# Channel MLP as two passes with the pre-activations in DRAM, the first pass as seven block products, low-rank update ahead of both

## What was changed

The last pair's stage is replaced by `tail_steps`: 44 slots, in which for all 36 tiles x is loaded, split, multiplied into z, then x is loaded again, the low-rank product is added to it (u), u is stored to DRAM, transposed, and the transpose stored to DRAM too. Slots 0 to 17 go among the spatial product, 18 to 26 among the output product, 27 to 43 behind it. The weights are split and summed in quads of 2 x 128 hidden channels, and each batch's transposed u is loaded again and split into seven operands. Pass one takes each of 8 batches x 8 quads as a 2 x 2 block product made of seven products instead of eight (the Winograd form of Strassen's scheme): each of the seven is 6 matmuls of 128x288. Its results are put together by ScalarE copies and VectorE adds and stored to DRAM (c_d). Pass two goes over nine groups of 512 tokens: it loads the pre-activations, applies relu and the split, multiplies by w_ch2, and adds u, which it loads again. The loops of this part are unrolled.

```diff
-def last_pair_steps():
-
-    z = [s for n in range(T) for s in ((("zsplit", (0, n)), ("z", (0, n - 1))) if n else (("zsplit", (0, 0)),))] + [("z", (0, T - 1))]
-    z.insert(12, ("w_ch1", 0))
-    z.insert(18, ("w_ch1", 1))
-    ut = [("ut", (0, c)) for c in range(KC)]
-    rest = [("w_ch1", 2), ut[0], ("w_ch1", 3), ut[1], ("w_ch2", 0), ut[2], ut[3]]
-    return U + spread(SPATIAL, z) + Y[:3] + spread(Y[3:-1], rest) + Y[-1:]
-
-
+U_TILES = [0, 1, 2, 3, 8, 4, 5, 6, 7]
 Z_TILES = [8, 0, 1, 2, 3, 4, 5, 6, 7]
-
-
-def group_steps(g6):
-
-    steps = []
-    if g6 == 0:
-        steps.append(("ch1", (g6, 0)))
-    for f in range(FC):
-        if g6 % NG == NG - 1 and f < T:
-            steps.append(("zsplit", (g6 // NG + 1, f)))
-        if f + 1 < FC:
-            steps.append(("ch1", (g6, f + 1)))
-        elif g6 + 1 < 2 * NG:
-            steps.append(("ch1", (g6 + 1, 0)))
-        if g6 % NG == NG - 1 and 0 < f <= T:
-            steps.append(("z", (g6 // NG + 1, f - 1)))
-        if 10 < f < 11 + KC:
-            steps.append(("ut", (g6 + 1, f - 11)))
-        steps.append(("ch2", (g6, f)))
-    steps.append(("out", g6))
-    return steps
+Y_LAST = [0, 8, 1, 2, 3, 4, 5, 6, 7]
+NT = T * PAIRS
+NQ = FC // 2
+HB = S // 2
+QUADS = B * NQ
+W11, W12, W22, S1, S2, S3, S4 = range(7)
+X11, X21, X22, T1, T2, T3, T4 = range(7)
+PRODUCT = {1: (W11, X11), 2: (W12, X21), 3: (S4, X22), 4: (W22, T4), 5: (S1, T1), 6: (S2, T2), 7: (S3, T3)}
+def low_slots(first, last):
+    out = []
+    for s in range(first, last):
+        slot = [(step, s - lag) for step, lag in (("zsplit", 0), ("z", 1), ("lr", 7), ("turn_u", 8)) if 0 <= s - lag < NT]
+        out.append(slot)
+    return out
+def tail_steps():
+    spatial = SPATIAL + [("gate", NS - 1)]
+    y = [("y_last", n) for n in range(T)]
+    with_y = low_slots(18, 27)
+    for at, prep in ((8, ("cw", 1)), (5, ("cw", 0)), (3, ("ub", 0))):
+        with_y.insert(at, [prep])
+    after = low_slots(27, NT + 8)
+    after.insert(14, [("cw", 3)])
+    after.insert(9, [("cw", 2)])
+    return U + [("rem", 0)] + spread(spatial, low_slots(0, 18)) + spread(y, with_y) + [s for slot in after for s in slot]
...
+        c1r = put("c1r", [P, 2, KC, 2, P], F32, place["wi_h"])
+        xg = put("xg", [P, 6, DM], F32, end["c1r"])
+        ustage = put("ustage", [P, 3, KC, P], F32, end["xg"])
+        z_sb = put("z_sb", [P, 2, DM], F32R, end["ustage"])
+        ub1 = put("ub1", [P, 7, 2, 2, HB], F32R, place["wi_h"])
+        ub1_raw = put("ub1_raw", [P, 7, 2, 2, HB], F32, place["ub1"])
+        assert end["z_sb"] <= end["ub1"]
+        ub0 = put("ub0", [P, 7, 2, 2, HB], F32R, end["ub1"])
+        ub0_raw = put("ub0_raw", [P, 7, 2, 2, HB], F32, place["ub0"])
+        ub, ub_raw = [ub0, ub1], [ub0_raw, ub1_raw]
+        ur = put("ur", [P, KC, 2, HB], F32, end["ub0"])
+        assert end["ur"] <= end["stack"]
+        quad_bytes = 4 * 7 * 2 * 2 * P
+        w_at = end["ur"]
+        c1w = [put(f"c1w{q}", [P, 7, 2, 2, P], F32R, w_at + q * quad_bytes) for q in range(NQ)]
+        c1w_raw = [put(f"c1w_raw{q}", [P, 7, 2, 2, P], F32, w_at + q * quad_bytes) for q in range(NQ)]
...
+            def load_zx(N):
+                p, t = N // T, Z_TILES[N % T]
+                if N >= 3:
+                    sp.wait_ge(z_mm, N - 2)
+                tile_stored(p, t)
+                sp.dma_start(zx_raw[:, N % 3], x2_d[p, t]).then_inc(zx_landed[N % 3], 16)
+            def load_xg(M):
+                p, t = M // T, U_TILES[M % T]
+                if M >= 6:
+                    sp.wait_ge(tr_done, M - 5)
+                    sp.wait_ge(u_stored[M % 6], 16 * (M // 6))
+                tile_stored(p, t)
+                sp.dma_start(xg[:, M % 6], x2_d[p, t]).then_inc(xg_landed[M % 6], 16)
...
+            for step, a in tail_steps():
+                if step == "zsplit" and a + 3 < NT:
+                    load_zx(a + 3)
+                elif step == "lr":
+                    if a + 4 < NT:
+                        load_xg(a + 4)
+                elif step == "turn_u":
+                    sp.wait_ge(u_added, a + 1)
+                    sp.dma_start(u_d[a // T, U_TILES[a % T]], xg[:, a % 6]).then_inc(u_stored[a % 6], 16)
+                    sp.wait_ge(ut_copied, a + 1)
+                    sp.dma_start(ut_d[:, :, a * P:(a + 1) * P].rearrange("c p n -> p c n"),
+                                 ustage[:, a % 3]).then_inc(ut_stored[a % 3], 16)
+                elif step == "ub":
+                    sp.wait_ge(spatial_done, NS * PAIRS)
+                    load_ur(0)
+                elif step == "cw":
+                    load_c1(a + 2)
...
+            def load_cr(n):
+                g = n // 4
+                quads = NQ * ((DM * g + DM - 1) // S + 1)
+                for r in range(3):
+                    sp.wait_ge(c_stored[r], 16 * ((quads - 1 - r) // 3 + 1))
+                if n >= 3:
+                    sp.wait_ge(hid_lo, 4 * n - 8)
+                src = c_d[4 * (n % 4):4 * (n % 4) + 4, :, g * DM:(g + 1) * DM].rearrange("f p n -> p f n")
+                sp.dma_start(cr[:, n % 3], src).then_inc(cr_landed[n % 3], 16)
...
+            def token_sums(b):
+                pool.wait_ge(ur_landed, 16 * (b + 1))
+                if b >= 2:
+                    pool.wait_ge(p3_done, NQ * (b - 1))
+                x11, x12, x21, x22 = (ur[:, 2 * k:2 * k + 2, j] for k in range(2) for j in range(2))
+                into = [ub_raw[b % 2][:, t, 1] for t in range(7)]
+                nc.gpsimd.tensor_tensor(into[T1], x12, x11, ALU.subtract).then_inc(t_sum, 1)
+                nc.gpsimd.tensor_tensor(into[T3], x22, x12, ALU.subtract).then_inc(t_sum, 1)
+                pool.wait_ge(t_sum, 4 * b + 1)
+                nc.gpsimd.tensor_tensor(into[T2], x22, into[T1], ALU.subtract).then_inc(t_sum, 1)
+                pool.wait_ge(t_sum, 4 * b + 3)
+                nc.gpsimd.tensor_tensor(into[T4], x21, into[T2], ALU.subtract).then_inc(t_sum, 1)
...
+            dve.wait_ge(z_mm, NT)
+            dve.wait_ge(lr_done, NT)
+            for n in range(QUADS + 1):
+                x = 4 * (n % 2)
+                m = n - 1
+                if n:
+                    dve.wait_ge(s3_done, n)
+                    dve.wait_ge(p4_done, n)
+                    nc.vector.tensor_tensor(cst[:, m % 3, 1, 0], ps[:, 6 - x, 0:HB], sn[:, 1], ALU.add).then_inc(c21_done, 1)
+                if n < QUADS:
+                    dve.wait_ge(s1_done, n + 1)
+                    dve.wait_ge(p2_done, n + 1)
+                    if n >= 3:
+                        dve.wait_ge(c_stored[n % 3], 16 * (n // 3))
+                    nc.vector.tensor_tensor(cst[:, n % 3, 0, 0], ps[:, x + 1, 0:HB], sn[:, 0], ALU.add).then_inc(c11_done, 1)
+                if n:
+                    dve.wait_ge(p5_done, n)
+                    nc.vector.tensor_tensor(cst[:, m % 3, 1, 1], ps[:, 7 - x, 0:HB], sn[:, 1], ALU.add).then_inc(c22_done, 1)
+                    dve.wait_ge(p3_done, n)
+                    dve.wait_ge(s2_done, n)
+                    nc.vector.tensor_tensor(cst[:, m % 3, 0, 1], ps[:, 7 - x, 0:HB], sn[:, 2 + m % 2], ALU.add).then_inc(c12_done, 1)
...
+            def low_rank(M):
+                p, t = M // T, U_TILES[M % T]
+                pe.wait_ge(z_ready, 2 * p + (1 if M % T < KC else 2))
+                if M:
+                    pe.wait_ge(u_added, M)
+                o = ps[:, 4]
                 if t < T - 1:
-                    nc.tensor.matmul(ps[:, 4 + k], lv[:, t % KC * P:(t % KC + 1) * P], z_sb[:, t // KC], start=True, stop=False)
+                    last = nc.tensor.matmul(o, lv[:, t % KC * P:(t % KC + 1) * P], z_sb[:, t // KC], start=True, stop=True)
                 else:
                     pe.wait_ge(lr_rounded, 2)
-                    nc.tensor.matmul(ps[:, 4 + k], lv_rem[:, 0], z_sb[:, 0], start=True, stop=False)
-                    nc.tensor.matmul(ps[:, 4 + k], lv_rem[:, 1], z_sb[:, 1], start=False, stop=False)
+                    nc.tensor.matmul(o, lv_rem[:, 0], z_sb[:, 0], start=True, stop=False)
+                    last = nc.tensor.matmul(o, lv_rem[:, 1], z_sb[:, 1], start=False, stop=True)
+                last.then_inc(lr_done, 1)
+            def product(n, which, bank, onto=False):
+                q, buf = n % NQ, n // NQ % 2
+                a, b = PRODUCT[which]
+                for k in range(2):
+                    o = ps[:, bank, 0:HB]
+                    wh, wl, xh, xl = c1w[q][:, a, 0, k], c1w[q][:, a, 1, k], ub[buf][:, b, 0, k], ub[buf][:, b, 1, k]
+                    nc.tensor.matmul(o, wh, xh, start=not onto and k == 0, stop=False, skip_group_check=onto)
+                    nc.tensor.matmul(o, wh, xl, start=False, stop=False, skip_group_check=onto)
+                    made = nc.tensor.matmul(o, wl, xh, start=False, stop=k == 1, skip_group_check=onto)
+                return made
...
+            pe.wait_ge(y_copied, T * PAIRS)
+            for n in range(QUADS + 1):
+                x, m = 4 * (n % 2), n - 1
```

(207 more changed lines are left out.)

433 lines of the change are left out of this document (209 added, 224 removed).

## The computation

```python
def _moe2_ref(x, U, V, w_ch1, w_ch2) -> np.ndarray:
    xt = x.transpose(0, 2, 1)
    h = xt @ U @ V
    u = x + h.transpose(0, 2, 1)
    ch = np.maximum(u @ w_ch1, 0.0) @ w_ch2
    return (u + ch).astype(np.float32)
```

## The kernel as it stood

| | |
|---|---|
| median of 3 runs | 1397.95 us (1396.84 to 1398.05) |
| span of the profiled execution | 1394.8 us |
| TensorE busy | 1372.3 us (98%) |
| VectorE, ScalarE, GpSimd busy | 496.8, 343.6, 133.2 us |
| granted clock of TensorE | full in nearly all of the span |
| DMA | 85.16 MB, mean 61 GB/s |
| matmuls of `ch1` (128x384) | 2304 |
| matmuls of `ch2` (128x512) | 1728 |

### One profiled run, no edit

How to read it: one execution, slowest core, us unless ns; L and a number is a source line. 1 busy time by engine, 2 the same in 40 slices (tenths; PEclk the granted TensorE clock), 3 DMA queues, 4 the chain that set the end, 5 groups by cost and what they waited for, 6 DMA issues and landing times.

```text
span 1394.8 us, 22598 instructions
## 1 busy us (share of the span) xinstructions
PE 1372.3 (98%) x9202; PEld 1238.9 (89%) x9202; DVE 496.8 (36%) x863; ACT 343.6 (25%) x673; POOL 133.2 (10%) x127
## 2 busy tenths in 40 slices
PE   6999999999999999999999999999999999999998
PEld 5899889889988988999899999998999999999987
DVE  7959247733934461121322121322121322121322
ACT  4433333333333452111221111221111221111221
POOL 3412111210221236000000000000000000000000
PEclk9999999999999999999999999999999999999999
DMA  8224302320320442020201020201020111020111
GB/s 302 60 69 123 114 1 87 114 75 12 127 84 19 174 156 93 1 68 1 76 16 46 1 68 1 68 23 47 1 68 0 54 37 46 0 69 0 46 46 46
DMA packets 35219, 85.16 MB, mean 61 GB/s; under 512 B 3504, under 2 KB 3632, under 8 KB 34352
## 3 DMA queue, kind: packets, MB, share of 16 engines
q1 hardware_dynamic: 32240, 74.25, 16.0%
q0 software_dynamic: 2880, 9.44, 1.7%
HBM read 64.80 MB, written 18.87 MB: 60 GB/s over the span
## 4 chain that ended last, share of the span: by engine, by line
PE 96%; DVE 1%; issue 1%; DMA 1%; POOL 0%; ACT 0%
PE ps L790 29%; PE ps L792 28%; PE ps L791 28%; PE ps L831 3%; PE ps L807 2%; PE ps L948 1%; PE ps L817 1%; PE ps L944 1%; PE ps L932 1%; PE ps L931 1%; PE ps L891 1%; PE ps L890 1%; PE ps L955 1%; POOL gt L448 0%; DMA xg<-x 0%
## 5 line engine op out<-in xcount | busy, mean ns | idle before, releaser
L765 DVE SCALAR_TENSOR_TENSOR hid_l<-ps,hid_h 128x384 fp32r<-128x384 f32 x192 | 107.0, 557 | 666.8 <-ACT hid_h L623 666.8
L623 ACT ACTIVATE hid_h<-ps 128x384 fp32r<-128x384 f32 x192 | 94.4, 492 | 704.9 <-PE ps L792 704.9
L790 PE MATMUL ps<-ug,c_h 128*128 128x384 f32 x768 | 258.8, 337 | 0.5 <-issue 0.5
L792 PE MATMUL ps<-ug,c_l 128*128 128x384 f32 x768 | 259.1, 337 | 0.0
L791 PE MATMUL ps<-ug,c_h 128*128 128x384 f32 x768 | 257.9, 336 | 0.0
L790 PE MATMUL ps<-c,hid_h 128*128 128x512 f32 x576 | 229.4, 398 | 0.0
L792 PE MATMUL ps<-c,hid_l 128*128 128x512 f32 x576 | 226.9, 394 | 0.0
L791 PE MATMUL ps<-c,hid_h 128*128 128x512 f32 x576 | 226.2, 393 | 0.0
L790 PEld LDWEIGHTS ps<-ug,c_h 128*128 128x128 f32 x768 | 144.3, 188 | 8.8 <-issue 0.9
L791 PEld LDWEIGHTS ps<-ug,c_h 128*128 128x128 f32 x768 | 144.2, 188 | 8.0
L792 PEld LDWEIGHTS ps<-ug,c_l 128*128 128x128 f32 x768 | 144.0, 188 | 0.0
(11 more groups left out here) (114 smaller groups left out, 1849.2 us busy)
## 6 DMA issues: line engine op xcount, KB each, us to landing
qk_in<-in_qkv SPq DMA_DIRECT2D x36, 512.0 KB, 4.1
zx_raw<-x SPq DMA_DIRECT2D x45, 256.0 KB, 2.7
xg<-x SPq DMA_DIRECT2D x14, 768.0 KB, 4.9
v_in<-in_qkv SPq DMA_DIRECT2D x36, 256.0 KB, 3.3
x<-y_sb POOLq DMA_DIRECT2D x36, 256.0 KB, 2.3
out<-o_sb SPq DMA_DIRECT2D x36, 256.0 KB, 2.2
c_raw<-in_w_c SPq DMA_DIRECT2D x8, 1024.0 KB, 6.6
wi_raw<-in_w_in SPq DMA_DIRECT2D x2, 1024.0 KB, 7.3
```

The costliest lines, as they stand in the source:

```text
L623: nc.scalar.activation(hid_h[:, f % 2], ps[:, f % 2, 0:GN], ACT.Relu).then_inc(hid_hi, 1)
L765: nc.vector.scalar_tensor_tensor(out=hid_l[:, f % 2], in0=ps[:, f % 2, 0:GN], scalar=0.0, in1=hid_h[:, f % 2], op0=ALU.max, op1=ALU.subtra ...
L790: nc.tensor.matmul(outs, lh, rh, start=first, stop=False)
L792: return nc.tensor.matmul(outs, ll, rh, start=False, stop=last)
```

## On the chip

Change in run time: +2.5%.

The changed kernel takes 1431.88 us in the median of 4 runs (1429.98 to 1434.54), against 1397.39 us for the kernel before; the ratio is 1.025 with a 95% interval of 1.0237 to 1.0262. The forecast was 1390 us, faster.

The account below looks back on a forecast made before the run. TensorE, 98% busy, was taken as the bound where the change acts: 62 us of work saved, less idle or cost of 4, 34, 12 and 4, gives 8 us less, 1390 us; range 1368 to 1416, chance of faster 0.58.

Parts of the forecast that it names:

- 50 us for the last 17 slots: Low-rank stage behind the output product: 50 us with no large product beside them, 16 filled by own matmuls, 34 idle.
- 12 us of idle TensorE in the output products: Output product: loading the first batch of u and splitting its sums stall engines 8 us each, TensorE covers 4 of each.
- 4 us for the turn and restart around pass one: Turn between the passes (w_c2 and first pre-activations) and the restart: together 4 us of cost.
- Pricing pass one by the spacing of matmuls: Pass one: 2304 matmuls of 384 columns, 405 us, become 2688 of 288 at 131 ns, 353 us: 52 us less.
- 62 us less TensorE work: Whole kernel: 52 us from the first product, an estimated 10 from transposing u once and dropping a round of z.
- The 4 us allowed for idle time in the spatial product: Spatial product, carrying part of the low-rank slots: about 4 us of idle TensorE.
- The slot was sized by bandwidth: Low-rank stage: up to four 256 KB blocks per slot at 375 GB/s at most need 2.8 us; 3.2 taken.
- the round trip of a load: Low-rank slots, strongest risk: 4.0 us by DMA traffic and load round trips, TensorE idle 25 us longer, 1415 us; slower 0.30.

## Review

### Why the prediction was wrong

**What was measured.** The changed kernel took 1431.9 us, 2.5% more than the 1397.4 us before, where 1390 us and a gain of 8 us were forecast. The main cause is the low-rank stage put ahead of both passes, in which z, u and the transpose of u are made for all tokens and u goes out to DRAM. With that stage left out, pass one started 118 us earlier and the kernel took 1317.7 us. Against the kernel before, what stands ahead of the MLP also grew by 118 us, for steps that had taken some 55 us between the MLP's products. So moving them cost some 63 us, while the two products gained 27 us and the end of the kernel 3.

Of the time of the stage and the passes, 43.5 us were in the order in which the in-order queues wait. The arithmetic and the bytes stayed the same, and three orders were changed: the load of x for the addition was asked for two slots ahead instead of four, the first batch's u was loaded earlier and split over several slots, and the splits in pass one came a quad (5.6 us) later. The kernel then took 1388.4 us, ratio to the kernel before 0.9938 (0.9922 to 0.9955). That lies near the 1390 us of the forecast, but by other terms: the work saved was larger, and the waits too, some 14 us in pass one alone where 4 were allowed.

The steps of the forecast that failed are its prices for waiting: 50 us for the last 17 slots, which took 64; 12 us of idle TensorE in the output products, which lost some 32; and 4 us for the turn and restart around pass one, which lost some 24.

**Pricing pass one by the spacing of matmuls held.** The forecast took 131 ns for a matmul of 288 columns and 353 us for 2688 of them; in the undisturbed part of pass one they come every 133 ns (750 in 100 us), which makes 358 us against an estimated 405 us before. The forecast of 62 us less TensorE work was a little low: counted by stage from the start of the last spatial product, the work fell by about 71 us. Before, TensorE had hardly any gaps there: 34 + 27 + 857 = 918 us. After, by counts and spacings, it has an estimated 45 (spatial) + 35 (output) + 17 (last slots) + 358 + 392 = 847 us. The second product took 392 us, where its spacing before gives 396. The 4 us allowed for idle time in the spatial product held: it took 49 us.

**The slot was sized by bandwidth, and the queue's order set it.** The forecast divided the 1.05 MB of a slot (four blocks of 256 KB) by 375 GB/s, got 2.8 us and took 3.2, and gave 50 us for the last 17 slots. They took 64 us, 3.8 us each. Seventeen slots of 3.2 us would be 54 us; the forecast does not say why it has 50, and its last slots carry fewer blocks, so part of the 14 us may be in that sum. The slot itself was too short because the sync queue asks for the landing of the store of u issued one slot before, ahead of the load into the same buffer. In a slot of 3.9 us that store landed 3.5 us after its issue, and for the last 1.9 us of them the queue stood and issued nothing. With that load asked for two slots ahead instead of four, a slot fell to 2.9 us, the transfers rose from 262 to 342 GB/s, and the kernel to 1417.0 us. With half the bytes in three transfers of four, the store landed in 2.5 us, the slot took 3.1 us at a DMA share of 0.62, and the kernel 1417.8 us. So the landing was the price, not the bandwidth. With all three orders changed the last 17 slots took 55 us, 3.2 us each. The Trainium skill, "DMA: Bandwidth & Descriptors", section "Anatomy of one DMA — SWDGE (gpsimd) path", has, for transfers issued by GpSimd, a fixed part of about 2 us in each, mostly the receipt from the memory written, and says that DMA engines do not wait on semaphores: the wait sits on the issuing sequencer. The trace agrees on the wait, with the queue standing 46 us in 25 waits for stores; stores of 256 KB issued by the sync queue land in 2.2 us in the kernel before (the output) and in 3.6 us in the changed one (u).

The forecast did name the round trip of a load as its strongest risk, with slots of 4.0 us and 1415 us for the kernel. The size of the slot was nearly right there, but the round trip was that of a store, and the two other losses, told next, were priced no higher in it.

**The stall in the output products was seen and undersized.** The forecast had 16 us of standing engines, 4 of them covered, so 12 idle. The output products took 66.8 us where their own matmuls and the stage's need an estimated 35 at the full clock: some 32 us lost, 19.4 in one wait. ScalarE stood 12.3 us for the first batch's transposed u: 4.7 until the sync queue issued its load and 7.5 until it landed. Then ScalarE and VectorE split for 9.7 us (the sums on GpSimd took 1.4 to 1.9 us each). TensorE stood meanwhile, and its granted clock was 0.68 in the mean from 540 to 560 us. With the load issued three slots earlier and the splits one per slot, these products ended 15.4 us sooner, and the kernel took 1413.2 us.

**Pass one's own waits were the step left out.** The forecast gave 4 us to the turn between the passes and the restart. Pass one took 382 us, 24 more than its matmuls need. ScalarE, which also copies the partial sums that TensorE builds on, stood three times behind a load (5.4, 6.2 and 7.4 us), and TensorE waited three times for such a copy (10.9 us in all). Its granted clock was 0.83 in the mean from 680 to 700 us and 0.87 from 1000 to 1020, where it was full from 800 to 900. With those splits one quad later pass one took 369.6 us and the kernel 1420.4 us. The remaining 12 us were not taken apart; the start at a low clock (0.68 in the window from 640 to 660 us, the turn into pass one) is likely among them.

**The sum.** Against the forecast: 9 us better in TensorE's work and 3 us at the end, 14 us worse in the last slots, 20 in the output products, 20 in pass one. That is 42 us, as is the measured distance to the forecast; several terms are estimates, so that they meet to the microsecond is partly luck.

### What to carry to other kernels

A wait in a queue that issues for several streams stops all of them. When a load takes a buffer whose store is the last thing issued, the loop cannot be shorter than that store's landing. Ask for it a slot or two later before counting bytes: here one number was worth 15 us.

Put work that depends on a fresh load as late in each in-order engine as its consumer allows, and spread it. Here splits of pass one that came one quad (5.6 us) too early on ScalarE cost TensorE the wait and then a lower clock, 12 us in all.

Moving work out of a loop bound by TensorE to a place of its own exposes its latency: some 55 us of low-rank steps that lay between large products (856.7 us less an estimated 405 and 396 for the two products) became a stage that costs 118 us. The saving of the new product (an estimated 47 us without its waits) has to pay for that, and with good order the kernel came out only 9 us ahead.

### What was unexpected of the hardware

The DMA rate was no constant of the stage. The same four transfers of 256 KB per slot ran at 262 GB/s at a busy share of 0.86 in the kernel as changed, and at 351 GB/s at a share of 1.05 with better order; an upper bound taken from rate over share (305 GB/s here) would have been too low. The same division in the kernel before (225 GB/s at 0.60) gave 375 GB/s, more than any window of 20 us read here reached. The landing of a store was no constant either: 2.2 us in the median for the output's 256 KB in the kernel before, 2.5 us for u at half the size with smaller transfers beside it, 3.6 us for u in the stage as changed, and 4.1 us with all three orders changed, where it no longer held the queue up. That the traffic beside it makes the difference fits these figures, but no run changed it alone.
